# Keys and queries by features on 112 partitions with zeros between the heads, one block copy on GpSimd, more fillers in the first join

### What is the reference?

```python
def _attn_ref(q, k, v, beta):            # B, H, S, D = 4, 8, 768, 48, float32
    k_n = k / (norm(k, axis=-1) + 1e-6)
    for t in range(S):                    # state: (B, H, D, D), from zero
        y[:, :, t] = einsum('bhd,bhde->bhe', q[:, :, t], state)
        v_old = einsum('bhde,bhd->bhe', state, k_n[:, :, t])
        state = state + beta[:, :, t] * einsum('bhd,bhe->bhde', k_n[:, :, t], v[:, :, t] - v_old)

x = y as (B*S = 3072, H*D = 384)
x = ((x @ w_a) * (x @ w_b)) @ w_out                          # 384 -> 1536 -> 384
h = x @ w_in                                                 # 384 -> 2048
out = (maximum(h, 0) + alpha * minimum(h, 0)) @ w_out2       # 2048 -> 384
```

### What does the change do?

Keys and queries by features are laid out on the host with 64 rows to a head, of which 16 are zeros, so that one DMA covers 112 partitions and a DMA for slots 3 and 4 covers 64; the memsets of the unused rows and the waits for them are gone. The copy of the lower blocks of 8 (`LOW` with `EB`, first pair only) goes from ScalarE to GpSimd, and ahead of `GC` in the list. `VS` of the first pair comes behind the solver's rows in the list. The fillers are 12 instead of 9 before the first product, 2 to 5 behind each of the rows 4 to 15 (36 in all; before, 2 behind each of the rows 4 to 14, 22 in all), and 7 instead of 3 behind the last row.

```diff
@@ -126,7 +126,7 @@
         su = sb("su", [P, 2, 2, UH, D])
         y_sb = sb("y_sb", [P, U, P])
 
-        gz, consts, padded = sem("gz"), sem("consts"), sem("padded")
+        gz, consts = sem("gz"), sem("consts")
         vinit = sem("vinit")
         b_ld, al_ld, na_ok = sem("b_ld"), sem("al_ld"), sem("na_ok")
 
@@ -211,15 +211,16 @@
 
 
         seq = [("LK", 0, 0), ("LK", 0, 1)] + [("LT0", i, e) for i in range(2) for e in range(2)]
-        seq += [("LT", 1, 0), ("LT", 1, 1), ("LV", 0), ("LV", 1), ("LK", 1)] + [("WL", n) for n in range(RG)] + [("VS", 0), ("VS", 1)]
-        seq += [("F", 3)] * 9 + [("SQ", 0), ("KS", 0), ("SQ", 1), ("KS", 1), ("KN", 0), ("KI", 0)]
+        seq += [("LT", 1, 0), ("LT", 1, 1), ("LV", 0), ("LV", 1), ("LK", 1)] + [("WL", n) for n in range(RG)]
+        seq += [("F", 3)] * 12 + [("SQ", 0), ("KS", 0), ("SQ", 1), ("KS", 1), ("KN", 0), ("KI", 0)]
         seq += [("GK", 0), ("GE", 0, 0), ("GE", 0, 1), ("DG0", 0), ("GK", 1), ("GE", 1, 0), ("GE", 1, 1), ("DG0", 1), ("IN", 0)]
-        seq += [("GQ", 0), ("GQ", 1), ("GC",), ("LOW", 0, EB), ("GG", 2, 0), ("LOW", 0, BB), ("GG", 3, 0), ("GG", 2, 1), ("GG", 3, 1)]
-        for n in range(4, 15):
-            seq += [("F", 3, R16 + n)] * 2
+        seq += [("GQ", 0), ("GQ", 1), ("LOW", 0, EB), ("GC",), ("GG", 2, 0), ("LOW", 0, BB), ("GG", 3, 0), ("GG", 2, 1), ("GG", 3, 1)]
+        for n, some in ((4, 2), (5, 2), (6, 2), (7, 2), (8, 2), (9, 2), (10, 3), (11, 3), (12, 4), (13, 4), (14, 5), (15, 5)):
+            seq += [("F", 3, R16 + n)] * some
         for n in range(1, ROWS + 1):
             seq += [("ROW", 0, n)]
-        seq += [("XT", 0)] + [("F", 3, ROWS)] * 3
+        seq += [("VS", 0), ("VS", 1)]
+        seq += [("XT", 0)] + [("F", 3, ROWS)] * 7
 
         seq += [("PT", 0, 0, 0), ("PT", 0, 1, 0)]
         beside0 = {(0, "H2"): [("PT", 0, 1, 1), ("SQ", 2)], (0, "H3"): [("KS", 2)], (0, "HY"): [("XL", 0, 0, T)],
@@ -376,10 +377,12 @@
                                 yv[T * y_half(h) + e:T * y_half(h) + e + n, :, h // 2, lo:hi]
                                 ).then_inc(x_ld, 16)
 
+        BOTH = slice(0, T + D)
+
         def load_kq(queue, p, e):
-            queue.dma_start(kqz(p)[LOW[0], e, 0:4], kq[p, e, 0].rearrange("d s (w t) -> d s w t", t=T)).then_inc(kq_ld[p % 2], 16)
-            queue.dma_start(kqz(p)[LOW[1], e, 0:3], kq[p, e, 1, :, 0:3].rearrange("d s (w t) -> d s w t", t=T)).then_inc(kq_ld[p % 2], 16)
-            queue.dma_start(kqz(p)[LOW[1], e, 4], kq[p, e, 1, :, 3].rearrange("d (w t) -> d w t", t=T)).then_inc(kq_ld[p % 2], 16)
+            queue.dma_start(kqz(p)[BOTH, e, 0:3], kq[p, e, BOTH, 0:3].rearrange("d s (w t) -> d s w t", t=T)).then_inc(kq_ld[p % 2], 16)
+            for h, rows in enumerate(HALVES):
+                queue.dma_start(kqz(p)[rows, e, 3 + h], kq[p, e, rows, 3].rearrange("d (w t) -> d w t", t=T)).then_inc(kq_ld[p % 2], 16)
 
         def other_blocks(engine, c):
             for i in (2, 3):
@@ -397,17 +400,17 @@
                     sp.dma_start(k_raw[0][:, e].rearrange("p w d -> p (w d)"), kr[0, :, e]).then_inc(k0_ld[e], 16)
                 elif kind == "LT0":
                     _, i, e = st
-                    if i:
-                        sp.wait_ge(vinit, 4)
-                    for h, rows in enumerate(LOW):
-                        two = slice(1, 4 + h, 2 + h) if i else slice(0, 3, 2)
-                        sp.dma_start(kq0[rows, e, two], kq[0, e, h, :, i:i + 3:2].rearrange("d s (w t) -> d s w t", t=T)
-                                     ).then_inc((qt0_ld if i else kt0_ld)[e], 16)
+                    if i == 0:
+                        sp.dma_start(kq0[BOTH, e, 0:3:2], kq[0, e, BOTH, 0:3:2].rearrange("d s (w t) -> d s w t", t=T)
+                                     ).then_inc(kt0_ld[e], 16)
+                    else:
+                        sp.dma_start(kq0[BOTH, e, 1], kq[0, e, BOTH, 1].rearrange("d (w t) -> d w t", t=T)).then_inc(qt0_ld[e], 16)
+                        for h, rows in enumerate(HALVES):
+                            sp.dma_start(kq0[rows, e, 3 + h], kq[0, e, rows, 3].rearrange("d (w t) -> d w t", t=T)
+                                         ).then_inc(qt0_ld[e], 16)
                 elif kind == "LT":
                     _, p, e = st
-                    if p < 3:
-                        sp.wait_ge(padded, p)
-                    else:
+                    if p > 2:
                         for b in range(2):
                             sp.wait_ge(*is_full(b, "HY", 2 * p - 3))
                     load_kq(sp, p, e)
@@ -498,7 +501,7 @@
                 kind = st[0]
                 if kind == "GK":
                     c = st[1]
-                    pe.wait_ge(kt0_ld[c], 32)
+                    pe.wait_ge(kt0_ld[c], 16)
                     for j in range(UH):
                         for hf in range(2):
                             for h, rows in enumerate(LOW):
@@ -507,7 +510,7 @@
                     mm.then_inc(gk_full, 1)
                 elif kind == "GQ":
                     c = st[1]
-                    pe.wait_ge(qt0_ld[c], 32)
+                    pe.wait_ge(qt0_ld[c], 48)
                     pe.wait_ge(gk_free, 2 * c + 2)
                     for j in range(UH):
                         for hf in range(2):
@@ -782,6 +785,8 @@
                 elif kind == "LOW":
 
                     _, p, n = st
+                    if (p, n) == (0, EB):
+                        continue
                     act.wait_ge(solve, NSOL * p + (R8 if n == EB else R16) + 1)
                     if n == EB:
                         act.copy(low8[:], bass.AP(inv[:].tensor, EB * SB + EB, [[SB * SB, P], [BB * SB + BB, 2], [1, EB], [SB, EB]])
@@ -907,7 +912,6 @@
             dve.memset(warm[:], 1.0).then_inc(vinit, 1)
             dve.wait_ge(vinit, 1)
             dve.memset(inv[:].rearrange("p c r -> p (c r)")[:, 0:SB * SB:SB + 1], 1.0).then_inc(vinit, 1)
-            dve.memset(kq0[:, :, 3:5], 0.0).then_inc(vinit, 1)
 
 
             SQ = SB * SB
@@ -1185,7 +1189,6 @@
 
         @block.gpsimd
         def _(pool):
-            pool.memset(kq1[1][:, :, 3:5], 0.0).then_inc(padded, 1)
             pool.memset(ident[:], 0.0).then_inc(gz, 1)
             pool.wait_ge(gz, 1)
             pool.affine_select(out=ident[:], in_=ident[:], compare_op=ALU.not_equal, fill=1.0, base=0,
@@ -1203,8 +1206,6 @@
                 pool.affine_select(out=upper[quad(i), 1], in_=upper[quad(i), 1], compare_op=ALU.is_gt,
                                    fill=0.0, base=0 if i % 2 else -SB, pattern=[[1, T]], channel_multiplier=-1).then_inc(consts, 1)
             pool.wait_ge(consts, MASKS)
-            pool.memset(kq1[0][:, :, 3:5], 0.0).then_inc(padded, 1)
-            pool.wait_ge(padded, 2)
 
             pool.wait_ge(gk_free, 2)
             other_blocks(pool, 0).then_inc(dgp_ok, 1)
@@ -1219,7 +1220,11 @@
             ins.then_inc(pick_ok, 1)
             for st in seq:
                 kind = st[0]
-                if kind == "VS":
+                if kind == "LOW" and st[1:] == (0, EB):
+                    pool.wait_ge(solve, R8 + 1)
+                    pool.tensor_copy(low8[:], bass.AP(inv[:].tensor, EB * SB + EB, [[SB * SB, P], [BB * SB + BB, 2], [1, EB], [SB, EB]])
+                                     ).then_inc(low_ok, 1)
+                elif kind == "VS":
                     c = st[1]
                     p, j = divmod(c, 2)
 
@@ -1253,7 +1258,8 @@
     def by_feature(x):
 
         y = x.reshape(2, B // 2, H // 2, 2, S // (2 * T), 2, T, D)
-        return y.transpose(4, 5, 3, 7, 0, 1, 2, 6).reshape(S // (2 * T), 2, 2, D, 2, B * H // 4, T)
+        y = _np.pad(y.transpose(4, 5, 3, 7, 0, 1, 2, 6), [(0, 0)] * 3 + [(0, T - D)] + [(0, 0)] * 4)
+        return y.reshape(S // (2 * T), 2, 2 * T, 2, B * H // 4, T)
 
     def by_unit(w):
 
@@ -1262,10 +1268,10 @@
 
     k, q = by_feature(inputs["k"]), by_feature(inputs["q"])
     swapped = _np.concatenate([k[..., 1, :, T // 2:], k[..., 1, :, :T // 2]], axis=-1)
-    kq = _np.stack([k[..., 0, :, :], q[..., 0, :, :], swapped, q[..., 1, :, :]], axis=4)
+    kq = _np.stack([k[..., 0, :, :], q[..., 0, :, :], swapped, q[..., 1, :, :]], axis=3)
     rows = by_token(inputs["k"])
     return {
-        "kq": kq.reshape(kq.shape[:5] + (-1,)),
+        "kq": kq.reshape(kq.shape[:4] + (-1,)),
         "kr": rows.reshape(P, S // (2 * T), 2, -1).transpose(1, 0, 2, 3),
         "v": by_token(inputs["v"]).reshape(P, S // T, -1).transpose(1, 0, 2),
         "beta": by_token(inputs["beta"]).reshape(P, -1),
```

### What does the profiler show before the change?

How to read it: one execution, slowest core, us unless ns; L and a number is a source line. 1 busy time by engine, 2 the same in 40 slices (tenths; PEclk the granted TensorE clock), 3 DMA queues, 4 the chain that set the end, 5 groups by cost and what they waited for, 6 DMA issues and landing times.

```text
span 1009.2 us, 23146 instructions
## 1 busy us (share of the span) xinstructions
PE 986.9 (98%) x9823; PEld 828.3 (82%) x9823; DVE 557.7 (55%) x883; ACT 374.1 (37%) x698; POOL 111.3 (11%) x109
## 2 busy tenths in 40 slices
PE   5899999999999999999999999999999999999998
PEld 4468878897888898888888788889788888888898
DVE  7869764565765444676344495445477443322433
ACT  3345345552324342324343322434132433312433
POOL 4125554450000010000001000001000000000000
PEclk9999999999999999999999999999999999999999
DMA  9248889788965566875557786457666456766662
GB/s 219 77 147 284 287 277 286 246 289 261 268 188 158 168 204 202 233 228 173 160 161 234 210 249 182 153 160 219 192 185 188 142 158 196 225 191 193 192 191 80
DMA packets 88117, 203.34 MB, mean 201 GB/s; under 512 B 11568, under 2 KB 31152, under 8 KB 87536
## 3 DMA queue, kind: packets, MB, share of 16 engines
q1 hardware_dynamic: 87584, 201.56, 65.9%
q10 hardware_dynamic: 432, 0.30, 0.1%
HBM read 166.04 MB, written 31.46 MB: 196 GB/s over the span
## 4 chain that ended last, share of the span: by engine, by line
PE 95%; DVE 3%; issue 1%; DMA 1%; ACT 0%; SPq 0%; POOL 0%; DVEq 0%; POOLq 0%
PE bank L477 29%; PE bank L478 28%; PE bank L479 28%; PE bank L535 2%; PE bank L639 1%; PE bank L560 1%; PE bank L585 1%; PE bank L604 1%; PE bank L591 1%; PE bank L588 1%; PE bank L633 1%; PE bank L636 1%; DMA kq<-in_kq_dram 1%; PE bank L516 0%; PE bank L505 0%
## 5 line engine op out<-in xcount | busy, mean ns | idle before, releaser
L882 ACT CAST g_hi<-g_sb 128x512 fp32r<-128x512 f32 x168 | 104.2, 620 | 243.0 <-DVE g_sb L1161 152.8
L477 PE MATMUL bank<-x_hi,w_two 128*128 128x512 f32 x432 | 169.8, 393 | 0.0
L478 PE MATMUL bank<-x_lo,w_two 128*128 128x512 f32 x432 | 168.5, 390 | 0.0
L479 PE MATMUL bank<-x_hi,w_two 128*128 128x512 f32 x432 | 168.2, 389 | 0.0
L1166 DVE SCALAR_TENSOR_TENSOR g_sb<-f_sb,neg_alpha,e_sb 128x512 f32<-128x512 f32 x96 | 75.7, 789 | 165.4 <-ACT f_sb L877 165.3
L1172 DVE TENSOR_TENSOR g_lo<-g_sb,g_hi 128x512 fp32r<-128x512 f32 x168 | 121.2, 721 | 68.2 <-ACT g_hi L882 67.9
L477 PE MATMUL bank<-w_two,g_hi 128*128 128x384 f32 x384 | 130.8, 341 | 0.0
L479 PE MATMUL bank<-w_two,g_lo 128*128 128x384 f32 x384 | 128.8, 335 | 0.0
L478 PE MATMUL bank<-w_two,g_hi 128*128 128x384 f32 x384 | 128.6, 335 | 0.0
L1161 DVE TENSOR_TENSOR g_sb<-e_sb,bank 128x512 f32<-128x512 f32 x72 | 49.4, 686 | 137.3 <-PE bank L479 137.0
L477 PE MATMUL bank<-m_hi,w_two 128*128 128x512 f32 x288 | 115.8, 402 | 0.0
(11 more groups left out here) (126 smaller groups left out, 1360.2 us busy)
## 6 DMA issues: line engine op xcount, KB each, us to landing
w_two<-split_scratch SPq DMA_DIRECT2D x340, 384.0 KB, 3.5
split_scratch<-w_two SPq DMA_DIRECT2D x68, 384.0 KB, 4.5
v_raw<-in_v_dram SPq DMA_DIRECT2D x12, 384.0 KB, 4.3
out_dram<-o_sb SPq DMA_DIRECT2D x23, 192.0 KB, 3.7
kq<-in_kq_dram SPq DMA_DIRECT2D x10, 384.0 KB, 5.8
k_raw<-in_kr_dram SPq DMA_DIRECT2D x5, 768.0 KB, 6.7
w_ring<-in_win_dram SPq DMA_DIRECT2D x16, 192.0 KB, 4.3
w_ring<-in_wout_dram SPq DMA_DIRECT2D x16, 192.0 KB, 4.4
```

Source lines behind the costliest of these rows:

```text
L477: pe.matmul(dst, lhs_hi, rhs_hi, start=start, stop=False)
L478: pe.matmul(dst, lhs_hi, rhs_lo, start=False, stop=False)
L479: return pe.matmul(dst, lhs_lo, rhs_hi, start=False, stop=stop)
L882: act.copy(g_hi[:, j % GR], g_sb[:, j % GR]).then_inc(gh_ok, 1)
```

### How long did it take before?

| what | value |
|---|---|
| time, median of 3 runs | 1011.25 us (1011.05 to 1012.45) |
| the profiled execution | 1011.05 us, its span 1009.2 us |
| TensorE busy | 986.9 us, 98% of the span |
| chain of waits over the whole span | TensorE 95%, VectorE 3% |
| TensorE from 68 us on | 937.5 of 941 us busy, granted clock 1.00 |
| first solver, VectorE, 14.5 to 42.2 us | idle 0.89 us ahead of the first join (L956), which waited for ACT L787 |
| TensorE inside one key and query product (L516), 14.7 to 20.5 us | idle 5.8 us, put down to "issue" |
| TensorE between two fillers, 38.4 to 40.2 us | idle throughout |
| H2 of the first chunk (L585, 64 matmuls), 42.31 to 43.81 us | 1.50 us; the same work of the second chunk 0.94 us at a granted clock of 1.00 |
| from the end of the first H2 to H3 (L588, 45.13 us) | 1.32 us, three fillers within; the copies it needs end at 44.45 us |
| DMA in 6.6 to 8.1 us, and in 23.6 to 27.4 us | 214 GB/s (keys and queries), 400 GB/s (weights and keys by token) |

### Did it help?

About level: a run takes 0.44% more time than it did.

The changed kernel took 1016.03 us (median of 5 runs, 1015.05 to 1017.42) against 1011.51 us before (1011.05 to 1012.58): ratio 1.0044, 95% interval 1.0033 to 1.0055, so 4.5 us slower. The profiled execution took 1016.17 us, its span is 1014.3 us against 1009.2.

A forecast was written before the change was run, and what follows sets the result against it. TensorE, busy nearly always from 68 us, was taken as the bound, so the first pair's earlier end counts, set until 42 us by VectorE's solver. Gains 0.87 + 0.4 + 1.15 = 2.4 us give 1008.8 us, range 1007.2 to 1010.5.

The forecast's parts named there:

- The first join: First pair's solver on VectorE: its wait for ScalarE's copy of the blocks of 8 goes, 0.87 us.
- The earlier start: Start of the first pair: earlier keys let the key products begin at about 7.7 us, taken as 0.4 us.
- the two terms: Ahead of the first H2: 0.87 us from the solver's wait for the copy and 0.4 us from earlier keys.
- The clock: First H2 and H3: fillers behind every row close TensorE's hole at 38.4 to 40.2 us, saving 1.15 us.
- the sum of 2.4 us: Whole gain, all ahead of the dense part: 0.87 + 0.4 + 1.15 = 2.4 us.
- nothing in the dense part takes it back: From 68 us on: TensorE's work is the same there, so the 2.4 us gain stays whole.
- off the path: Query product: its 5.8 us hole was said not to matter once GpSimd does the copy.
- The rival that was named: Fillers ahead of H2 run at 0.45 us each, not 0.18; H2 waits until 50 us, about 1018 us; slower: 0.06.

### Why was the prediction wrong?

**What set the time: where the borders of TensorE's instruction stream fell.** The stream comes by DMA in pieces of 256 instructions. The added fillers, with their waits, put 60 more ahead of the first pair's chain. A border that had stood in the dense matmuls came to stand in the picks of x (16 matmuls just ahead of the first dense one), and two others at the end of H1 and in H3 of the second chunk, and TensorE stood still there for 2.58, 0.93 and 1.37 us, with the clock at half for the work behind two of them, which cost about 2 us more. With 30 small matmuls (60 instructions) put into the kernel before, in a stretch where TensorE waits anyway, and nothing else of the change, the time was 1015.92 us against 1011.31, as with the whole change (1016.03). With the padded loads, the copy on GpSimd and the fillers of the later rows kept, and 60 instructions taken out again (fillers of the early rows, and waits), it was 1009.84 us against 1011.66, 0.21% faster than before.

**The longest wait is a queue, the shortest is not.** The DMA engines were 74 to 83% busy in 60 to 68 us with stores of weights and loads of v, and the transfer of the piece that the picks waited for started 4.19 us after the piece ahead had been begun. With that traffic issued behind the picks it started after 1.06 us, the hole in the picks was gone, and the time was 1012.01 us against 1011.66. The hole at the end of H1 had no other traffic beside it: its transfer started after 1.24 us and took 1.07 us, and TensorE was through 256 instructions in 2.68 us, where the next piece took 3.83 us to be ready. Before, the piece at this place held a wait for VectorE and took 3.95 us. At the hole in H3 the loads of x ran beside the transfer, which started after 1.98 us and took 1.57 us; how much of that hole they make was not taken apart.

**The first join: mechanism right, 0.2 us too much.** The prediction took 0.87 us for the solver's wait for the copy of the blocks of 8. The wait is gone. But the second of the two VectorE products beside the copy (0.93 us on GpSimd) took 0.89 us instead of 0.68, as in every trace with the copy on GpSimd and in none without it. The solver was 0.64 us ahead at the start and 1.28 us at the end of the join (25.16 us against 26.44), so the join brought 0.64 us.

**The earlier start: too little, and for the wrong reason.** The prediction took 0.4 us from earlier keys. The keys came 0.14 us later (8.27 us), and yet the solver started 0.64 us ahead. The norms were ready 0.5 us earlier (8.87 against 9.38 us), but VectorE's first step waited for the key product in both kernels. What was earlier is the end of that product: its matmuls followed each other after 14.6 ns instead of 26.7. With the fillers of the change and the loads of before the solver also started 0.58 us ahead (13.93 us); with the padded loads and the fillers of before only 0.13 us (14.38 us), and there the matmuls stood at 26.7 ns again. So the loads brought next to nothing here. The fast pace can't be put down to the three more fillers with certainty, since two other kernels with 9 fillers had it too. The kernel that had it after the change has a granted clock of 1.00 on record from 7.7 us; of the kernel before the trace has no record of the clock ahead of 35 us. The first H2 began 1.24 us earlier, where 1.27 was priced; that the two terms add up is luck, as one was too large and the other too small by the same 0.2 us. The prediction's working has a slip besides: twelve fillers at 0.45 us from 2.60 us end at 8.0, not at 7.7; they ended at 7.87.

**The clock: mechanism right, 0.2 us too much.** The prediction took 1.15 us from fillers that close the hole ahead of H2. H2 took 0.88 us at a granted clock of 1.00 instead of 1.50 at 0.50. But H3 came 1.03 us behind the end of H2, where 0.7 was priced: VectorE was still on another product when H2 ended at 41.95 us and began the copy that H3 needs at 42.28.

```profile
41.55 0.69 DVE L1087 TENSOR_TENSOR kq<-bank,upper 64x512 f32<-64x512 f32 x1
...
42.28 0.56 DVE L1099 COPY w_sb<-bank 128x384 f32<-128x384 f32 x1
...
42.98 0.88 PE L591 MATMUL bank<-w_sb,gs 32*32 32x48 f32 x64 [0.27 <-DVE w_sb L1099]
```

From the start of H2 to that of H3 it was 1.91 us instead of 2.82, a gain of 0.91; H3 began 2.15 us earlier than before, where the sum of the terms was 2.4. With the padded loads and the copy on GpSimd, but the fillers of before, the first H2 began 0.8 us earlier and the gain was lost again: H2 and H3 both took 1.50 us at a clock of 0.50, and the kernel took 1011.73 us against 1011.31.

**The step that failed: the sum of 2.4 us, of which "nothing in the dense part takes it back", and with it the 5.8 us hole set aside as "off the path".** The sum put 60 more instructions ahead of the chain at nothing; they cost 4.6 us by themselves. The dense part took the same time, as was said. But behind H3, and before the first dense matmul, 7.15 us were given back, in a stretch that the prediction didn't look at, since no work in it was changed: three waits for instructions of 4.88 us together, and about 2 us from the half clock behind two of them. The hole in the query product, in the middle of 128 equal matmuls and put down to nothing but issue while the DMA engines were full, was the sign that TensorE can wait for its own instructions. It was taken for harmless where it stood, and the question where the next such border would fall wasn't asked. The rival that was named, fillers at the slow rate that hold H2 back until 50 us, didn't come: the 43 fillers were done at 40.65 us. So 1016.03 us, near that rival's 1018, came about in another way.

The Trainium skill, in "Runtime: NRT & Kernel Launch", section "Instruction fetch mechanics", says that an engine's instructions are refilled in blocks of 16 KiB, 256 instructions, by a DMA queue of its own, and the traces agree: transfers of 16,384 bytes, and holes whose distances are multiples of 256 instructions. It also says that the cost of a boundary is "mostly hidden"; here it was hidden at most borders and cost 0.9 to 2.6 us at three of them after the change, and 5.8 us at one before it.

### What carries over to other kernels?

A hole put down to issue in the middle of equal matmuls was TensorE waiting for its instructions here, with DMA engines busy or idle. When a change adds or removes instructions ahead of a stretch in which short matmuls follow closely, find the borders by counting (every 256 instructions of its stream, weight loads, matmuls and waits alike) and look where they fall, and whether 256 instructions are run through in less than the 3.8 us that the next piece took without other traffic. Keep large transfers out of the few us ahead of such a border, and keep fillers few: one wait for a group instead of one for each matmul, and full width. A change in instruction count alone can move the time by 4.6 us, so before a part of a change is blamed, the count is to be held the same.

### What did the runs show of the hardware?

- At the three holes a piece of instructions was begun 1.3 to 1.5 us after its transfer had ended (1.65 us at the 5.8 us hole before). In the first pair the transfer took 0.9 to 1.6 us, and in the pair's chain it started 0.5 to 1.5 us after the piece ahead was begun when the DMA engines were idle, 1.2 to 2.5 us after it with the loads of x beside it, 2.9 us (before) and 4.2 us (after) with the stores of weights and loads of v. Among the long matmuls of the dense part it started even before the first matmul of the piece ahead (98.14 against 99.52 us in the kernel before), and no hole stood there. The hole with no other traffic shows a whole turn of 3.83 us for 256 instructions. The chain's steps of 64 small matmuls (128 instructions) take 0.88 us each, so two of them with no wait between would outrun this even without traffic (an estimate from these two numbers).
- Holes of this kind can cost twice. Behind the hole of 1.37 us 64 matmuls took 1.50 us at a granted clock of 0.50, where they took 0.95 us before at 1.00; behind that of 2.58 us nine picks took 3.13 us. But in the kernel before with 60 instructions more, the work behind a hole of the same 1.37 us ran at 1.00 (64 matmuls in 0.88 us). What decides it stays open.
- With 104 matmuls of 16 columns in place of four fillers of 512 the granted clock stayed at 0.50 until 40.3 us, where the changed kernel had 1.00 from 31.6 us on.
- The loads on 112 partitions moved more in the same time: 1.40 MB in 5 to 10 us against 1.11 MB, and 1.27 against 1.03 MB in 10 to 15 us, by the DMA queues' rows. The keys landed no earlier all the same. That more bytes had to land would explain it; this was not tested.
- In one execution 64 matmuls of the key product took 1.16 us and in another 128 took 3.85 us, with the same shapes: an early stretch can run at two paces, and what it gains is not to be put down to a change without looking at it.
